# State read turned behind its step's output group, state pass and opening reordered, one opening subtraction on GpSimd

## The diff under test

Seven places are edited.

1. Opening, GpSimd: the low part of the first half of the first batch's weights `a` is subtracted on POOL instead of DVE, with a semaphore of its own.
2. Opening, value block 1: `make_v(0, 1)` writes to `aux` instead of `acc[0:2]`, waits for the second exponential that reads `aux`, and `down(0, 0)` no longer waits for its low part; `flip_a2(0, 0)` does.
3. Opening, DVE: `split_piece(0)` moves behind the first maximum of step 0.
4. Batches 1 to 7: `turn_read` moves on PE from ahead of `down` of the step to behind it.
5. The same step on DVE: `keep_sread` moves behind `route_slots`.
6. State pass: the split of the chunk of `w_in` for step f+2 moves into `g_step`, ahead of the high part on ACT and of the low part on DVE.
7. State pass: DVE turns the first rows of the experts after step 4 instead of step 14; only the copy of the scales stays at 14.

```diff
...
         scT_ready, max2_ready, exp2_done, a2T_ready = sem("scT_ready"), sem("max2_ready"), sem("exp2_done"), sem("a2T_ready")
         sc_turned, sc_shifted, exp1_done, a_ready, a_turned = sem("sc_turned"), sem("sc_shifted"), sem("exp1_done"), sem("a_ready"), sem("a_turned")
+        aT_lo_first = sem("aT_lo_first")
         aT_hi_done, aT_lo_done, a2_ps, a2_ready = sem("aT_hi_done"), sem("aT_lo_done"), sem("a2_ps"), sem("a2_ready")
...
             pool.wait_ge(XT_in_s, 16)
             for i in range(NPIECE):
+                if i == 3:
+                    pool.wait_ge(aT_hi_done, 1)
+                    pool.tensor_tensor(aT_lo[0][:, 0, :], scT[:, 0, :], aT_hi[0][:, 0, :].bitcast(fp32), ALU.subtract).then_inc(aT_lo_first, 1)
                 if i >= 3:
...
                     pe.matmul(o, v_hi[0][:, g, cols], aT_hi[0][:, g, :], start=(g == 0), stop=False)
                 for g in range(2):
-                    pe.wait_ge(aT_lo_done, g + 1)
+                    if g == 0:
+                        pe.wait_ge(aT_lo_first, 1)
+                    else:
+                        pe.wait_ge(aT_lo_done, 2)
                     pe.matmul(o, v_hi[0][:, g, cols], aT_lo[0][:, g, :], start=False, stop=False)
...
                     pe.wait_ge(y_kept_a, 2 * b)
                     pe.wait_ge(y_kept_v, 2 * b)
-                if f == 0 and b == 0:
-                    pe.wait_ge(v_lo_done, v_count(0, 1, 1))
                 if b == 0 and f % 2 == 0:
...
                     flip_y(r, 1)
                 elif f == 3 and r is None:
+                    pe.wait_ge(v_lo_done, v_count(0, 1, 1))
                     flip_a2(0, 0, aux[0])
...
                         pe.wait_ge(yT_ready, 4 * r + 2)
                     flip_y(r, 3)
-                elif f == 14 and a is not None:
-                    turn_read(a)
             def beside_down(b, f):
...
                 elif f == 13 and a is not None:
                     read_states(a)
+                elif f == 14 and a is not None:
+                    turn_read(a)
                 elif f == 15 and a is not None:
...
                         up_states(f)
                     if b == 0 and f == 1:
-                        pe.wait_ge(half_turned, 2)
-                        make_v(0, 1, to=acc[0:2])
+                        pe.wait_ge(exp2_done, 2)
+                        make_v(0, 1)
                     beside_up(b, f)
...
                 act.mul(g_buf[:, n, 0:w], up_b[n][:, 0:w], 0.01).then_inc(scaled, 1)
                 beside_g(b, f)
+                if b == B and f + 2 < F1:
+                    chunk_hi(f + 2)
                 act.wait_ge(g_ready, u)
...
                     g_step(b, f)
                     if b == 0 and f == 0:
-                        keep_v(0, 1, of=acc[0:2])
+                        keep_v(0, 1)
                     if b == 0 and f in PIECE_AT:
...
                     if b == B - 1 and f == F1 - 1:
                         chunk_hi(0)
-                    if b == B and f + 2 < F1:
-                        chunk_hi(f + 2)
                     if b == B and f in FIRST_PIECE_AT:
...
                 dve.tensor_copy(sread[0:64, :, NS * a:NS * a + NS], s4[0:64, :, 0:NS])
                 dve.tensor_copy(sread[64:P, :, NS * a:NS * a + NS], s4[64:P, :, NS:2 * NS]).then_inc(sread_kept, 1)
-            def a_lo(a, g):
+            def a_lo(a, g, halves=1):
                 dve.wait_ge(aT_hi_done, 2 * a + g + 1)
-                dve.tensor_tensor(aT_lo[a % 2][:, g, :], scT[:, g, :], aT_hi[a % 2][:, g, :].bitcast(fp32), ALU.subtract).then_inc(aT_lo_done, 1)
+                dve.tensor_tensor(aT_lo[a % 2][:, g, :], scT[:, g, :], aT_hi[a % 2][:, g, :].bitcast(fp32), ALU.subtract).then_inc(aT_lo_done, halves)
             def v_rest(b, k, of=aux):
...
                 dve.wait_ge(scaled, u)
                 dve.tensor_tensor(g_buf[:, n, 0:w], g_buf[:, n, 0:w], up_b[n][:, 0:w], ALU.max).then_inc(g_ready, 1)
+                if b == 0 and f == 0:
+                    split_piece(0)
                 if b < B - 1:
                     beside_g(b + 1, f)
+                if b == B and f + 2 < F1:
+                    chunk_lo(f + 2)
                 dve.wait_ge(g_hi_done, u)
...
                     dve.tensor_tensor(xgT_lo[:, 2 * n:2 * n + 2, :], t_b[n][:, :].rearrange("p (c t) -> p c t", c=2),
                                       xgT_hi[:, 2 * n:2 * n + 2, :].bitcast(fp32), ALU.subtract).then_inc(xg_lo_done, 1)
-            def turn_quarters(i):
+            def turn_tiles(i):
                 dve.wait_ge(rows_in, 80 * i + 80)
...
                     dve.transpose(t_b[n][:, :].rearrange("p (k g t) -> p g k t", k=2, t=NS),
                                   xq[:, :, 2 * NS * n:2 * NS * n + 2 * NS].rearrange("p g (k d) -> p g k d", k=2)).then_inc(t_ready, 1)
+
+            def take_scales(i):
                 if not (isinstance(i, int) and i == 0):
...
                 dve.wait_ge(t_ready, 2 * i + 2)
                 dve.tensor_copy(s_next[:, :].rearrange("p (u o) -> p u o", o=1), s_in[:, :, 0:1]).then_inc(s_taken, 2 if isinstance(i, int) and i == 0 else 1)
+
+            def turn_quarters(i):
+                turn_tiles(i)
+                take_scales(i)
             def layer(b):
...
                     g_step(b, f)
                     if b == 0 and f == 0:
-                        v_rest(0, 1, of=acc[0:2])
+                        v_rest(0, 1)
                     elif b == 0 and f == 1:
...
                             a_lo(a, 1)
                             keep_read(a)
-                        elif f == 14:
+                    if r is not None and f == (14 if b < B else 10):
+                        route_slots(r, 4)
+                    if a is not None:
+                        if f == 14:
                             keep_sread(a)
                         elif f == 15:
                             v_rest(a, 0)
-                    if r is not None and f == (14 if b < B else 10):
-                        route_slots(r, 4)
                     if b == B and f == 14:
-                        dve.wait_ge(y_kept_a, 2 * B)
                         dve.wait_ge(rows_set, 64 * B)
-                        turn_quarters(0)
+                        take_scales(0)
                     if b == B - 1 and f == 0:
...
                     if b == B - 1 and f == F1 - 1:
                         chunk_lo(0)
-                    if b == B and f + 2 < F1:
-                        chunk_lo(f + 2)
+                    if b == B and f == 4:
+                        dve.wait_ge(y_kept_a, 2 * B)
+                        turn_tiles(0)
                     if b == B and f in FIRST_PIECE_AT:
...
             norm_rows(0, 1)
             turn_rows(0, 1)
-            a_lo(0, 0)
-            a_lo(0, 1)
+            dve.wait_ge(aT_lo_first, 1)
+            a_lo(0, 1, 2)
             v_rest(0, 0, of=acc[2:4])
...
             max_T(0, 0)
             max_T(0, 1)
-            split_piece(0)
             for b in range(B + 1):
...
```

## What the kernel has to compute

```python
# B, H, S, Ns, D = 8, 8, 512, 32, 64
scores = scale * x @ state.T;   a  = softmax(scores);   xread = a @ state
scores2 = scale * state @ x.T;  a2 = softmax(scores2);  sread = a2 @ x
x = concat([xread, sread], axis=2)          # laid out as 4608 tokens x 512
h = x @ w_in                                # 512 -> 2048
x = maximum(0.01 * h, h) @ w_out            # 2048 -> 512
logits = x @ w_gate                         # 8 experts, one chosen per token
e_idx = argmax(logits); gate_w = softmax(logits)[e_idx]; eom = sigmoid(x @ w_output_gate)
out = gate_w * eom[e_idx] * (relu(x @ w1[e_idx]) @ w2[e_idx])
```

## Where the time went without the edit

| what | value |
|---|---|
| median of three executions | 1134.91 us (1133.59 to 1134.99) |
| the profiled execution: its own time, its span | 1132.32 us, 1130.6 us |
| PE busy | 1107.4 us, 98% |
| PEld, DVE, ACT, POOL busy | 895.5, 624.0, 401.5, 206.9 us |
| mean granted TensorE clock | 0.999 |
| chain that ended last: PE, DVE, DMA, issue, ACT | 90%, 5%, 2%, 1%, 1% |

### Its profile

One profiled execution on the slowest core, in us unless ns is written; L12 is line 12 of the kernel. 1 busy time (PEld: TensorE's weight loads), 2 busy tenths in 40 slices (PEclk: granted clock), 3 DMA queues, 4 the chain that ended last, 5 costly groups with the idle time before them and its releaser, 6 DMA issues.

```text
span 1130.6 us, 18025 instructions
## 1 busy us (share of the span) xinstructions
PE 1107.4 (98%) x6514; PEld 895.5 (79%) x6515; DVE 624.0 (55%) x1365; ACT 401.5 (36%) x752; POOL 206.9 (18%) x297
## 2 busy tenths in 40 slices
PE   6999999999999999999999999999999999999997
PEld 2777777777777777777777888998998988889895
DVE  6684574664754854844844566745333335467242
ACT  4344334334434433443343355333111124154121
POOL 1100011020020020110110303532222232443231
PEclk9999999999999999999999999999999999999999
DMA  9398297495693891940030301277111112645110
GB/s 339 130 287 242 76 279 213 126 281 159 181 291 95 233 284 52 289 127 1 38 75 1 131 2 38 86 196 189 46 46 56 37 60 70 178 102 146 41 54 23
DMA packets 73010, 149.87 MB, mean 133 GB/s; under 512 B 11232, under 2 KB 12512, under 8 KB 72929
## 3 DMA queue, kind: packets, MB, share of 16 engines
q1 hardware_dynamic: 59696, 115.34, 36.5%
q0 software_dynamic: 13248, 33.71, 10.3%
HBM read 131.11 MB, written 92.01 MB: 197 GB/s over the span
## 4 chain that ended last, share of the span: by engine, by line
PE 90%; DVE 5%; DMA 2%; issue 1%; ACT 1%; POOL 0%; DVEq 0%; SPq 0%; ACTq 0%; POOLq 0%
PE bank L508 28%; PE bank L510 27%; PE bank L509 26%; PE bank L541 3%; PE bank L559 2%; DMA raw<-w_dram 1%; PE bank L575 1%; DVE w_lo L1333 1%; PE bank L583 1%; PE bank L519 1%; PE bank L548 1%; DMA XT<-xT_in_dram 0%; DVE g_buf L1196 0%; PE bank L793 0%; DVE gT_lo L1200 0%
## 5 line engine op out<-in xcount | busy, mean ns | idle before, releaser
L508 PE MATMUL bank<-wout_lo,gT_hi 128*128 128x512 f32 x544 | 215.9, 397 | 1.4 <-DVE gT_lo L1200 0.9
L510 PE MATMUL bank<-wout_hi,gT_hi 128*128 128x512 f32 x544 | 212.3, 390 | 0.0
L509 PE MATMUL bank<-wout_hi,gT_lo 128*128 128x512 f32 x544 | 212.0, 390 | 0.0
L1196 DVE TENSOR_TENSOR g_buf<-g_buf,bank 128x512 f32<-128x512 f32 (+1 forms) x144 | 94.2, 655 | 102.9 <-ACT g_buf L937 100.8
L508 PE MATMUL bank<-xgT_lo,w_hi 128*128 128x256 f32 x512 | 144.7, 283 | 0.6 <-DVE w_lo L1333 0.5
L510 PE MATMUL bank<-xgT_hi,w_hi 128*128 128x256 f32 x512 | 143.8, 281 | 0.0
L509 PE MATMUL bank<-xgT_hi,w_lo 128*128 128x256 f32 x512 | 143.8, 281 | 0.0
L937 ACT ACTIVATE g_buf<-bank 128x512 f32<-128x512 f32 (+1 forms) x144 | 82.5, 573 | 150.0 <-PE bank L510 148.3
L1200 DVE TENSOR_TENSOR gT_lo<-g_buf,gT_hi 128x512 fp32r<-128x512 f32 (+1 forms) x144 | 95.4, 662 | 72.9 <-ACT gT_hi L943 70.9
L404 POOL DMA_INDIRECT rows_dram<-y_buf,row_i x34 | 35.0, 1030 | 543.2 <-DVE row_i L1290 535.5
L943 ACT CAST gT_hi<-g_buf 128x512 fp32r<-128x512 f32 (+1 forms) x144 | 85.9, 597 | 134.3 <-DVE g_buf L1196 132.6
(11 more groups left out here) (217 smaller groups left out, 1740.8 us busy)
## 6 DMA issues: line engine op xcount, KB each, us to landing
rows_dram<-x_in_dram SPq DMA_DIRECT2D x17, 4128.0 KB
xq<-rows_dram POOLq DMA_DIRECT2D x88, 128.0 KB, 2.9
raw<-w_dram SPq DMA_DIRECT2D x20, 512.0 KB
raw<-w_dram SPq DMA_DIRECT2D x10, 1024.0 KB
X<-x_in_dram SPq DMA_DIRECT2D x8, 1024.0 KB
XT<-xT_in_dram SPq DMA_DIRECT2D x7, 1024.0 KB, 5.7
win<-w_in_dram SPq DMA_DIRECT2D x4, 1024.0 KB, 13.0
y_buf<-w_out_dram POOLq DMA_DIRECT2D x6, 512.0 KB, 6.5
```

The costliest lines, as they stand in the source:

```text
L508: pe.matmul(o, l_hi, r_lo, start=first, stop=False)
L509: pe.matmul(o, l_lo, r_hi, start=False, stop=False)
L510: return pe.matmul(o, l_hi, r_hi, start=False, stop=last)
L1196: dve.tensor_tensor(g_buf[:, n, 0:w], g_buf[:, n, 0:w], up_b[n][:, 0:w], ALU.max).then_inc(g_ready, 1)
```

## On the chip

Faster: a run takes 0.56% less time than it did.

| what | before | changed |
|---|---|---|
| median of four executions | 1134.66 us (1133.59 to 1134.99) | 1127.97 us (1127.25 to 1128.37) |
| ratio, 95% interval | | 0.9944 (0.9931 to 0.9956) |
| profiled execution: its time, its span | 1132.32 us, 1130.6 us | 1127.97 us, 1126.3 us |
| PE busy | 1107.4 us | 1104.6 us |

The kernel became 6.7 us faster by the medians, where 2.7 us were forecast and the range ended at 1130.4 us.

A forecast was written before the change was run, and what follows sets the result against it. PE, busy for 1107.4 of 1130.6 us, was taken as the bound, so only its idle time could shrink. The terms 0.9 + 0.9 + 0.7 + 0.5 = 3.0 us, taken as 2.7, gave 1132.2 us; range 1130.4 to 1134.5.

The forecast's parts named there:

- The turn of the state read: Batches, PE: behind `down` the turn arrives 2.8 us later and no longer waits for DVE's copy; gain 0.9 us.
- The end of the state pass: PE's wait for the last low part goes as DVE turns the experts' first rows at step 4; gain 0.9 us.
- The chunks of `w_in`: State pass: PE's two waits for chunks go as the chunk split comes ahead of the low part; gain 0.7 us.
- The wait ahead of the first `down`: Opening: PE's wait for the value block's low part goes, since that sum's banks are free; gain 0.5 us.
- The subtraction on POOL: Opening: gains nothing, since DVE did it while PE waited 1.7 us for the second high part.
- the way to the other side: Opening: POOL's subtraction over 3 us or slowing DVE's chain, plus new state-pass waits, ends at 1135.5 us; chance of slower 0.08.
- The allowance of 0.3 us: Whole kernel: 2.7 us taken of the 3.0 us sum, as some may come back as waits elsewhere.

## Looking back

### Why the prediction was wrong: the stalls named were right, their sizes were not

The cause of the outcome: PE was the bound, and the change took away its stalls at the turn of the state read and in the state pass. With the turn moved alone the kernel took 1130.71 us, with the state pass changed alone 1130.86, with the opening changed alone 1133.69, against 1133.98 before. These gains of 3.3, 3.1 and 0.3 us come to 6.7 us, and the whole change took 6.7 us off its own four executions of before (6.0 against the 1133.98). The parts add up, as far as intervals of about 1 us to each side can tell.

**The turn of the state read: forecast 0.9 us, measured 2.2 in the traces and 3.3 by the medians.** This is the step that failed most. The prediction had PE wait ahead of `down` for DVE's copy of the read, and moved behind `down` the turn waits no more; that was right. It priced the wait at the 0.9 us that the view of waits lists for five such turns (the sixth, 0.15 us, stands there under another cause). That is too small for one shown reason, and perhaps for a second. The view of waits counts from the modelled end of the matmul ahead, whose row is 0.39 us long, while the next could start after 0.23; a stall listed as 0.21 us cost 0.43, and the six stalls 2.2. The second is that the wait differs between executions. It hangs on the moment at which DVE learns that PE's read of the states is done. Beside POOL's four indirect transfers that came 1.2 to 1.3 us late, in 8 of 42 batches 1.9 to 2.1 us, and such a late one cost PE about 0.7 us more where the turn stood ahead of `down`. The profiled execution of before had none of them; that of the kernel with the opening changed alone, whose turn stands as before, had three and took 1135.86 us. With POOL's transfers moved behind the turn in the kernel before, and POOL's loop written out for it, the delay fell to 0.05 us in every batch and the kernel took 1131.76 us against 1133.87. At the rate of 8 in 42 the late ones add 0.8 us (6 batches x 0.19 x 0.7) to the 2.2, an estimate of 3.0 for the measured 3.3. That the late ones make up this rest is argued, not shown: the interval of the 3.3 us, 2.0 to 4.1, holds the 2.2 too. The turn behind `down` no longer feels the delay: `down` gives it 2.8 us.

The Trainium skill, Perfetto Trace Analysis, section Tensor Engine Instruction (MATMUL, LD_WEIGHTS), says that the profiler estimates a matmul's end from its size and does not observe it. The trace fits that: it has rows of 0.39 us whose starts lie 0.23 us apart.

**The end of the state pass: forecast 0.9 us, measured 1.3.** The prediction had PE wait there for the last low part, held up on DVE by the turn of the experts' first rows. The place and the cause were right: the turn of the rows alone, moved to step 4 in the kernel before, gained 1.28 us in the trace and took 1132.30 us against 1133.87. DVE had room for its 1.31 us at step 4, as said.

**The chunks of `w_in`: forecast 0.7 us, measured 1.8** (3.04 us of the whole state pass less 1.28, from two traces). The prediction took the two listed waits of PE for the split chunks, and was right that they go. They cost 0.75 and 0.36 us start to start, and two more stalls of about 0.2 us each were not listed, since they ended about with the modelled row of the matmul ahead. That is 1.5 us; the slower restarts behind the stalls, which went too, are the likely rest.

**The wait ahead of the first `down`, for the low part of the value block: forecast 0.5 us, measured 0.6.** Up to that `down` the changed kernel lags 1.4 us, from it on 0.76. Right in kind.

**The subtraction on POOL: forecast 0, measured a loss of about 1 us.** The prediction named a slower DVE chain beside it as the way to the other side and left it out of the sum. It was right that nothing was to be won, since DVE did the subtraction beside ACT's cast of the second high part, off the path that PE waited for. It was wrong to price its neighbour at nothing: POOL subtracts for 1.26 us from 14.58, and the DVE multiplication that begins at 14.94 takes 1.45 us instead of 0.69. That multiplication is on the path to the second high part, and PE started on it 3.20 us behind its first matmul of this kind instead of 2.45 (listed as waits of 2.7 and 1.7). With the subtraction back on DVE the multiplication took 0.69 us, the first layer ended 1.0 us earlier, and the kernel took 1126.96 us instead of 1127.97. The doubled multiplication is shown; the 1 us of the whole kernel is less sure, since the intervals of the two ratios overlap.

The Trainium skill, SBUF — State Buffer, section SBUF: two separate sides, says that a DVE operation with two SBUF inputs and a GpSimd one that reads SBUF exclude each other for a whole instruction, and that the one that starts first goes first. An estimate by that rule has the multiplication run from POOL's end at 15.84 to 16.53. The trace has its end at 16.39, so it agrees but for 0.14 us.

**The allowance of 0.3 us for waits that come back elsewhere** was not needed in the layers: the trace after lists no wait above 0.3 us that was not there before, beside the longer one in the opening.

**The level.** The forecast set its gain against the median of 1134.91 us and took the terms from a profiled execution of 1132.32 us. The 2.6 us between them stand for time that this trace did not show. Three things that differ between executions are seen in other traces: the late releases, by the estimate above 0.8 us; the start of the kernel, where with an unchanged opening PE waited up to 1.1 us longer for the first inputs; and the stretch behind the state pass, 0.3 us or more longer in six traces of other kernels with the same code there. How the 2.6 us divide was not measured.

### What to carry over

Price a stall of PE by the starts of the matmuls around it, against the usual distance, and not by the idle time listed; at 0.2 us a stall that is a factor of two, and stalls that end within the row of the matmul ahead are not listed. Compare the profiled execution with the median of the timed ones before summing: where it is well below, some wait is longer in the others, and a short one that comes back in each layer is a suspect. Work moved to GpSimd to free DVE is priced with the DVE instruction that runs beside it.

### What the runs showed of the hardware

- Engines that wait for a matmul's semaphore can be released late beside POOL's indirect transfers. For the read of the states it was 0.05 us after the modelled end of the matmuls in batches without transfers, and 1.2 to 1.3, at times 1.9 to 2.1 us, beside them. DVE and SP were released at the same time (165.84 both), so it is not DVE alone that was held. PE's own next matmuls went on meanwhile. Moving the transfers away removed the delay at this place, and another, behind the matmuls `make_v` of a value block, stayed beside them (1.61 us, 1.30 in the kernel before).
- It is PE's signal that is late. Up to 720 us no semaphore update of ACT or DVE in the eight traces comes more than 0.05 us behind its instruction, some 80 to 100 of them in each trace during an indirect transfer's row on POOL; 18 to 24 of PE's some 450 come late in each trace, by 0.2 to 2.8 us, all of them during such a transfer's row or within 1.6 us of its end. Not each of PE's is late there: with the transfers moved, one issued at 168.65 for 0.98 us, and ACT started 0.03 us behind the `up` that ended at 169.07. Whether the issue on POOL or the transfers' traffic does it was not tried.
- One POOL subtraction of 128x512 took 1.26 us where DVE takes 0.69, and the DVE multiplication beside it took 0.76 us more.
- The opening runs at half of PE's speed, and the clock column need not say so. Stretches of 18 to 20 us, before and after (length, then busy times of PE, PEld, DVE, ACT and POOL, then the granted clock, DMA share, GB/s):

```profile
18.00:20.00 2.00, 2.00 (x6) 1.27 (x5) 1.97 (x6) 0.33 (x1) 0.00 (x0) 1.00 1.08 335
```

```profile
18.00:20.00 2.00, 2.00 (x5) 1.05 (x5) 2.00 (x5) 0.74 (x1) 0.00 (x0) 0.50 1.09 335
```

In both, 512-column matmuls start 0.43 us apart at about 20 us, here those before:

```profile
20.27 0.63 PE L510 MATMUL bank<-aT_hi,v_hi 128*128 128x512 f32 x1
20.70 0.63 PE L508 MATMUL bank<-aT_lo,v_hi 128*128 128x512 f32 x1
```

That is 512 / 0.43 = 1191 columns per us, the lower of PE's two levels (1.2 GHz). Some microseconds later the starts lie 0.23 us apart, 2226 columns per us, which belongs to the upper one (2.4 GHz). The second stretch has the lower level in its clock, the first one does not: in that trace the record of the clock begins at 22.2 us, at full speed, and the column shows 1.00 ahead of it.
